# Padded keys and queries stored by column, with only each lane's own block loaded from a slot's second use on

## The edit

The slots and the arrays in memory hold column t outermost and then pair and head. The 32 columns of one lane, 16 blocks together, are one piece of 2 KB in each partition, where they were pieces of 128 bytes between zeros. Two successive columns of one block now lie 16 float32 (64 bytes) apart, and each matmul that reads a padded tile reads 64 columns at that step. The first load of a slot is of the whole slot, in one DMA of 384 KB. Every later load into the slot is two DMAs, one for each lane's own block (48 partitions x 2 KB, 96 KB), and the zeros in the slot stay; the waits count two DMAs for each later load.

```diff
--- before.py
+++ after.py
@@ -184,10 +184,10 @@
 
         room_k = PAIRS * H * 2 * CH
         wide_arena = sb("wide_arena", [P, RING * room_k])
-        k_pad = wide_arena[0:D2, :].rearrange("d (r p h t) -> d r p h t", r=RING, p=PAIRS, h=H)
+        k_pad = wide_arena[0:D2, :].rearrange("d (r t p h) -> d r t p h", r=RING, t=2 * CH, p=PAIRS)
         gate2_b = wide_arena[:, 0:E * HD].rearrange("p (e d) -> p e d", e=E)
         out_row = wide_arena[:, E * HD:(E + CT) * HD].rearrange("p (k d) -> p k d", k=CT)
-        q_pad = sb("q_pad", [D2, 2, PAIRS, H, 2 * CH])
+        q_pad = sb("q_pad", [D2, 2, 2 * CH, PAIRS, H])
         k_two = sb("k_two", [P, 2, H, D2])
         v_raw = sb("v_raw", [P, 2, H, D])
         v_s = sb("v_s", [P, 2, H, D])
@@ -315,12 +315,21 @@
 
         def load_channels(engine, c):
 
-            engine.dma_start(k_pad[:, c % RING, :, :, :].rearrange("d p h t -> d (p h t)"),
-                             k_pad_d[c]).then_inc(k_pad_in[c % RING], 16)
+            load_padded(engine, k_pad[:, c % RING], k_pad_d[c], c >= RING, k_pad_in[c % RING])
 
         def load_queries(engine, c):
-            engine.dma_start(q_pad[:, c % 2, :, :, :].rearrange("d p h t -> d (p h t)"),
-                             q_pad_d[c]).then_inc(q_in[c % 2], 16)
+            load_padded(engine, q_pad[:, c % 2], q_pad_d[c], c >= 2, q_in[c % 2])
+
+        def load_padded(engine, dst, src, zeros_stay, done):
+
+            if not zeros_stay:
+                engine.dma_start(dst.rearrange("d t p h -> d (t p h)"), src).then_inc(done, 16)
+                return
+            half = PAIRS * H * CH
+            for j in range(2):
+                own = slice(j * D, (j + 1) * D)
+                engine.dma_start(dst[own, j * CH:(j + 1) * CH].rearrange("d t p h -> d (t p h)"),
+                                 src[own, j * half:(j + 1) * half]).then_inc(done, 16)
 
         def load_keys(engine, c):
             engine.dma_start(k_two[:, c % 2, :, :], k_two_d[c]).then_inc(k_in[c % 2], 16)
@@ -1225,7 +1234,7 @@
             def gram_products(c, h0, h1):
 
                 if h0 == 0:
-                    pe.wait_ge(k_pad_in[c % RING], 16 * (c // RING) + 16)
+                    pe.wait_ge(k_pad_in[c % RING], 32 * (c // RING) + 16)
                     if c >= AHEAD:
                         pe.wait_ge(gram_ready, c)
                     elif c >= 2:
@@ -1233,19 +1242,19 @@
                 for h in range(h0, h1):
                     for p in range(PAIRS):
                         last = mm(bank(c)[p * 2 * CH:(p + 1) * 2 * CH, h * 2 * CH:(h + 1) * 2 * CH],
-                                  k_pad[:, c % RING, p, h, :], k_pad[:, c % RING, p, h, :])
+                                  k_pad[:, c % RING, :, p, h], k_pad[:, c % RING, :, p, h])
                 if h1 == H:
                     last.then_inc(G_full, 1)
 
             def asked_products(c):
 
-                pe.wait_ge(q_in[c % 2], 16 * (c // 2) + 16)
+                pe.wait_ge(q_in[c % 2], 32 * (c // 2) + 16)
                 if c > 0:
                     pe.wait_ge(asked_ready, c)
                 for h in range(H):
                     for p in range(PAIRS):
                         last = mm(P_ps[p * 2 * CH:(p + 1) * 2 * CH, h * 2 * CH:(h + 1) * 2 * CH],
-                                  k_pad[:, c % RING, p, h, :], q_pad[:, c % 2, p, h, :])
+                                  k_pad[:, c % RING, :, p, h], q_pad[:, c % 2, :, p, h])
                 last.then_inc(asked_full, 1)
 
             def norms(g):
@@ -1260,13 +1269,13 @@
                 for h in range(half * HH, (half + 1) * HH):
                     for p in range(PAIRS):
                         last = mm(KU_ps[half][p * 2 * CH:(p + 1) * 2 * CH, (h - half * HH) * D:(h - half * HH + 1) * D],
-                                  k_pad[:, c % RING, p, h, :], state[:, p, h, :])
+                                  k_pad[:, c % RING, :, p, h], state[:, p, h, :])
                 last.then_inc(KS_full, 1)
 
             def from_state(c, half):
                 for h in range(half * HH, (half + 1) * HH):
                     for p in range(PAIRS):
-                        nc.tensor.matmul(Y_ps[0][p * 2 * CH:(p + 1) * 2 * CH, h * D:(h + 1) * D], q_pad[:, c % 2, p, h, :],
+                        nc.tensor.matmul(Y_ps[0][p * 2 * CH:(p + 1) * 2 * CH, h * D:(h + 1) * D], q_pad[:, c % 2, :, p, h],
                                          state[:, p, h, :], start=h == 0, stop=False, skip_group_check=True)
 
             def new_values(c, half):
@@ -1581,6 +1590,13 @@
         a = a.reshape(B // 2, 2, H, T, CH, D).transpose(3, 1, 5, 0, 2, 4)
         return np.ascontiguousarray(a).reshape(T, 2, D, B // 2, H, CH)
 
+    def channels_beside_zeros(a):
+
+        out = np.zeros((T, 2, D, 2, CH, B // 2, H), a.dtype)
+        for j in range(2):
+            out[:, j, :, j] = a[:, j].transpose(0, 1, 4, 2, 3)
+        return out.reshape(T, 2 * D, -1)
+
     def beside_zeros(a):
 
         out = np.zeros((*a.shape[:-1], 2, a.shape[-1]), a.dtype)
@@ -1622,8 +1638,8 @@
     ins = {
         "k_two_d": np.ascontiguousarray(k_two.transpose(0, 2, 1, 3, 4, 5, 6)).reshape(T, P, H, 2 * D),
         "v_d": by_step(v),
-        "k_pad_d": np.ascontiguousarray(beside_zeros(kT)).reshape(T, 2 * D, -1),
-        "q_pad_d": np.ascontiguousarray(beside_zeros(qT)).reshape(T, 2 * D, -1),
+        "k_pad_d": channels_beside_zeros(kT),
+        "q_pad_d": channels_beside_zeros(qT),
         "beta_d": np.ascontiguousarray(beta.reshape(B, H, T // 4, 4, CH).transpose(3, 1, 0, 2, 4)).reshape(P, T // 4, CH),
 
         "modality_d": np.ascontiguousarray(
```

## The computation

```python
# q, k, v: (4, 8, 768, 48) float32; beta: (4, 8, 768)
k_n = k / (norm(k) + 1e-06)
for t in range(S):                     # one delta-rule step per position
    y[:, :, t] = q[:, :, t] @ state    # state: (B, H, 48, 48), starts at zero
    v_old = state^T k_n[:, :, t]
    state += beta[:, :, t] * outer(k_n[:, :, t], v[:, :, t] - v_old)
x = y as (3072 tokens, 384)
x = moe(x)      # best of 8 experts for each token: gate * relu(x @ w1[e]) @ w2[e]
out = moe2(x)   # each expert takes 384 tokens, greedily by logit: relu(x @ w1[e]) @ w2[e]
```

## The kernel as it stood

| | |
|---|---|
| time, median of 3 | 1003.59 us (1002.91 to 1004.31) |
| the profiled execution's own time | 1004.03 us |
| its span | 1002.2 us |
| mean granted TensorE clock | 0.908 of full speed |
| busy: TensorE matmul / weight load | 870.2 us (87%) / 724.5 us (72%) |
| busy: VectorE / ScalarE / GpSimd | 502.8 / 215.5 / 156.5 us |
| chain that ended last | TensorE 77%, VectorE 8%, DMA 7% |
| DMA traffic | 105.10 MB in 96544 packets |
| loads of padded queries | 24 of 384 KB |
| loads of padded keys | 24 of 384 KB |

### One profiled run, no edit

One profiled execution on the slowest core, in us unless ns is written; L12 is line 12 of the kernel. 1 busy time (PEld: TensorE's weight loads), 2 busy tenths in 40 slices (PEclk: granted clock), 3 DMA queues, 4 the chain that ended last, 5 costly groups with the idle time before them and its releaser, 6 DMA issues.

```text
span 1002.2 us, 26322 instructions
## 1 busy us (share of the span) xinstructions
PE 870.2 (87%) x10424; PEld 724.5 (72%) x10425; DVE 502.8 (50%) x1673; ACT 215.5 (21%) x599; POOL 156.5 (16%) x211
## 2 busy tenths in 40 slices
PE   4579999999994699999999994118899999999995
PEld 4459899899993587787778773117688877878873
DVE  3884766728415254454445443565665665655000
ACT  2123454334442111111111110001111111111120
POOL 2001011000000122212221211010202223223200
PEclk9596999859996799999999998558899999999997
DMA  8754788645733511112111110040431413404400
GB/s 206 190 143 137 179 226 228 173 135 146 174 102 97 200 41 36 44 32 95 38 40 32 32 41 19 6 142 18 158 121 62 159 68 116 160 25 168 171 17 16
DMA packets 96544, 105.10 MB, mean 105 GB/s; under 512 B 61993, under 2 KB 78519, under 8 KB 96320
## 3 DMA queue, kind: packets, MB, share of 16 engines
q1 hardware_dynamic: 70256, 56.79, 19.2%
q10 hardware_dynamic: 19792, 27.14, 10.0%
q0 software_dynamic: 6400, 19.78, 6.3%
HBM read 83.04 MB, written 20.84 MB: 104 GB/s over the span
## 4 chain that ended last, share of the span: by engine, by line
PE 77%; DVE 8%; DMA 7%; issue 3%; DVEq 2%; ACTq 1%; ACT 1%; SPq 1%; POOL 0%; POOLq 0%
PE M_ps L1223 36%; PE Y_ps L1223 29%; PE T_ps L1288 3%; PE Y_ps L1299 2%; PE Y_ps L1269 2%; DMA gram<-gram_row 2%; PE T_ps L1397 2%; DVE outer L656 2%; DVE lane_inv L661 1%; PE T_ps L1223 1%; DVE reached L751 1%; PE Y_ps L1308 1%; ACTq L336 1%; DMA arena<-inverses 1%; DMA wide_arena<-k_pad_d 1%
## 5 line engine op out<-in xcount | busy, mean ns | idle before, releaser
L1223 PE MATMUL M_ps<-xT,arena 128*128 128x128 f32 x2352 | 286.0, 279 | 3.2 <-SPq L430 2.1
L1223 PEld LDWEIGHTS M_ps<-xT,arena 128*128 128x128 f32 x2352 | 276.5, 194 | 15.2 <-SPq L430 2.7
L1223 PE MATMUL Y_ps<-arena,hiddenT 128*128 (+1 forms) x784 | 272.7, 494 | 0.0
L1223 PEld LDWEIGHTS Y_ps<-arena,hiddenT 128*128 128x128 f32 x784 | 143.1, 191 | 81.7 <-issue 1.8
L1176 ACT ACTIVATE hiddenT<-M_ps 128x512 f32<-128x512 f32 x98 | 58.5, 597 | 342.3 <-PE M_ps L1223 342.3
L888 DVE SCALAR_TENSOR_TENSOR gated<-y_row,wide_arena 128x384 bf16<-128x384 f32 x200 | 99.8, 555 | 4.2
L656 DVE SCALAR_TENSOR_TENSOR outer<-lane_inv,lane_scale,lane_gram 128x31 f32<-128x31 f32 (+15 forms) x186 | 74.8, 402 | 19.5 <-POOL lane_scale L494 4.2
L661 DVE TENSOR_TENSOR lane_inv<-lane_inv,outer 128x31 f32<-128x31 f32 (+15 forms) x186 | 63.8, 343 | 14.3 <-issue 0.4
L1223 PE MATMUL Y_ps<-chosen_b,reached 128*128 128x8 bf16 x1008 | 31.8, 167 | 36.9 <-DVE reached L751 36.9
L1223 PEld LDWEIGHTS Y_ps<-chosen_b,reached 128*128 128x128 bf16 x1008 | 31.2, 97 | 44.0 <-DVE reached L751 39.3
L1223 PE MATMUL M_ps<-wide_arena 96*64 96x64 f32 x768 | 39.2, 272 | 24.9 <-DMA wide_arena<-k_pad_d 13.8
(11 more groups left out here) (209 smaller groups left out, 880.3 us busy)
## 6 DMA issues: line engine op xcount, KB each, us to landing
arena<-w_d SPq DMA_DIRECT2D x20, 1536.0 KB, 7.4
q_pad<-q_pad_d ACTq DMA_DIRECT2D x22, 384.0 KB, 3.9
k_two<-k_two_d ACTq DMA_DIRECT2D x21, 384.0 KB, 4.2
wide_arena<-k_pad_d SPq DMA_DIRECT2D x12, 384.0 KB, 7.0
wide_arena<-k_pad_d ACTq DMA_DIRECT2D x12, 384.0 KB, 5.8
x_rows<-x_row SPq DMA_DIRECT2D x24, 192.0 KB, 4.1
v_raw<-v_d ACTq DMA_DIRECT2D x22, 192.0 KB, 3.1
lane_gram<-gram SPq DMA_DIRECT2D x6, 512.0 KB, 3.9
```

The costliest lines, as they stand in the source:

```text
L1223: return nc.tensor.matmul(out, lhsT, rhs, start=start, stop=stop)
```

## Timing with the edit

The edit cost 8.7% of the run time.

The changed kernel takes 1107.01 us (median of 4, 1089.53 to 1124.26) against 1003.74 us (median of 4, 1002.91 to 1004.31). The ratio to the kernel before is 1.0869, 95% interval 1.0815 to 1.0924: slower, by 103 us between the medians and by 8.7% in the ratio. The profiled execution took 1124.26 us; the one of before took 1004.03 us.

What follows compares the result with a forecast made beforehand. The prediction took TensorE to bound the attention from the first tile on. It summed 1003.6 us before, plus 37 for strided reads, minus 1, to about 1040 us, with a range of 1000 to 1090 us.

Steps and rivals of the forecast that it cites:

- The direction and the place: Slower by over 0.2%, chance 0.58; the change acts in the attention, up to about 311 us, which TensorE bounds.
- The price of the read: Padded-tile matmuls in the attention: a strided column costs half as much again, about 12 ns a matmul, 37 us over 3,072.
- the doubling: Weight loads of padded-tile matmuls: if a strided column's cost doubles, 75 us; a partial penalty was held likeliest.
- The gain from lighter loads: Attention: halved zero traffic gives back at most TensorE's idle, about 2.8 us, probably less than half of it.
- ScalarE's additional DMA issues: Two more DMAs a step at about 0.4 us each; 0.8 us absorbed in ScalarE's 1.79 us idle for the new state.
- The way to the other side: Padded-tile matmuls: float32 weights read slowly enough that the step is free; about 1001 us; faster by over 0.2%, chance 0.18.

## Review

### Why the prediction was wrong

The change loads only half of a padded slot's bytes from its second use on and, to have each lane's block in one piece, puts the columns of a block 64 bytes apart. I forecast 1040 us, in a range of 1000 to 1090; it took 1107 us. The direction and the place were right, the size was not.

**Main cause: TensorE reads the padded tiles at a step of 64 bytes.** With the layout alone changed and every load whole, the kernel took 1104.68 us beside 1002.68 us, 102 us of loss where the whole change cost 103. At full clock 32 matmuls of keys by queries went from 0.98 to 1.83 us. It is not the step as such: at 8 bytes the kernel took 1004.85 us, at 16 bytes 1134.33 us.

**The price of the read, a term mis-sized.** The prediction took a strided column to cost half as much again, 12 ns a matmul and 37 us over 3,072. Measured at full clock a matmul starts every 57 ns and not every 31, so the step costs about 26 ns, close to the doubling that the prediction had priced at 75 us and not held likeliest. The load of 64 weight columns, which the prediction let grow by 24 ns, went from 137 ns to about 203. In the traces the term is 60 us and not 26 ns times 3,072, 80 us, because part of before already ran at half clock and the matmuls ahead of 75 us are not counted. It also put the whole price on the weights, as a function of their number. With the queries alone strided, the moving side alone brought keys by queries from 0.98 to 1.78 us. With the keys alone strided, the weights alone brought them to 1.82 us. Either side is enough, and the two prices don't add.

**The clock, a term that was missing.** The prediction priced only the matmuls that read padded tiles. In the profiled executions these grew by 60 us, from 91.8 to 152.0, and TensorE's unchanged matmuls by 62 us, from 141.4 to 203.3, because the granted clock between 100 and 300 us was 0.54, at least three quarters of it at 1.2 GHz, where before it was 0.97 and 0.88 in the two halves. Where the clock fell, between 90 and 110 us, TensorE was busy without a gap (20.00 of 20 us), but at nearly double the time for each strided matmul. With 64 strided matmuls a tile the clock was 1.00 over the same stretch and the kernel took 1021.73 us; with the keys' 96 it was about 0.6 and took 1105.88 us, as much as with all 128. So the fall comes with the strided reads, and those of the keys are enough for it; what in them the clock answers to is not settled by these runs. The scatter of the changed kernel goes with the clock too: five executions took 1124.26, 1118.25, 1095.78, 1089.53 and 1087.48 us at clocks of 0.812, 0.817, 0.850, 0.856 and 0.863. In the last of them the clock's part is about 24 us, an estimate that leaves the read its 60.

**What the two parts are worth depends on each other.** A strided matmul of keys by queries takes the same 57 ns at either clock, and a contiguous one at half clock takes 55 ns. Where the clock was low before, the step costs next to nothing; where it was full, it costs 26 ns a matmul, and then what the clock adds to all the other matmuls.

**The gain from lighter loads: nothing contradicts the prediction, and its size was too small to measure.** The prediction gave them at most 2.8 us, the idle of TensorE in 100 us of the attention. With the loads cut to each lane's own block and the columns only 8 bytes apart, the kernel took 994.92 us, ratio 1.0028 (0.9926 to 1.0129), no measurable difference, and TensorE was idle for 3.4 us between 100 and 300 us, where before it was 3.2. ScalarE's additional DMA issues made no wait of TensorE: in the changed kernel no instruction of TensorE between 100 and 400 us waits for another engine.

**The way to the other side, that the present pace already hides the step**, holds at half clock alone (55 against 57 ns), which was not the clock of most of the attention before.

The Trainium skill (Advanced Engine Details and Errata, SBUF Cachelines) says that SBUF lines are of 16 bytes and that it takes two accesses to a line to hide its latency. Steps of 8 bytes between float32 columns put two of them in a line, steps of 16 or more only one. The runs agree with the rule, with 1004.85 us at 8 bytes, 1134.33 at 16 and 1104.68 at 64; they don't show the lines themselves. Why 16 bytes is dearer than 64 (62 against 57 ns for keys by queries) stays open.

### What to carry to other kernels

A layout that makes a DMA neater is paid for at every read of the tile: before moving a matmul operand's columns apart, count the matmuls that read it, either side of them, and keep float32 columns no more than 8 bytes apart, the largest step that was nearly free here, unless TensorE has time to spare. A saving off the path that sets the end, here half of a load that nothing waits for, can't pay for some 26 ns at each of 3,072 matmuls on it. And when matmuls slow down, price the clock with them: compare unchanged matmuls in both traces, since half of the profiled loss stood there. At half clock alone the step would have looked free.

### What the runs showed of the hardware

- A float32 matmul with 64 weight columns and 64 moving columns, in this sequence, starts every 31 ns when both are contiguous, every 32 ns at 8 bytes between columns, every 62 ns at 16 bytes and every 57 ns at 64 bytes, all at full clock.
- One strided side is enough: 56 ns with the moving side alone, 57 ns with the weights alone, 57 ns with both.
- A load of 64 float32 weight columns took 137 ns contiguous and about 203 ns at 64 bytes between columns.
- The strided pace is the same in ns at full and at half clock (1.83 us for 32 in both), so in this range TensorE's clock doesn't set it.
- TensorE's clock can fall to half and mostly stay there although the engine is never idle in the profile: 200.00 of 200 us busy at a clock of 0.54, 15 of its 20 windows of 10 us at 0.50.
